# Attention of a three-stage fp32 kernel: who makes the first biases and the low parts of q and k, and in which order q, k and v are loaded

### What does this kernel compute?

```python
# 2 batches, 8 heads, S = 768, head dim 64; n_global = 8, n_local = 96
scores = scale * q @ k.T                       # per head
keep = (key < n_global) | (0 <= rel < n_local)
scores = where(keep, scores - slope[h] * dist, -1e9)
a = exp(scores - max); a = a / (sum(a) + 1e-9)
x = a @ v
...
# mixer: u = x + (x.T @ U @ V).T;  x = u + relu(u @ w_ch1) @ w_ch2
# experts: 8 of them, top-1 by gate, with the previous token's expert kept where a local gate says so
#          out = p * (relu(x @ w1[e]) @ w2[e])
```

### Which lines change?

The distances are computed before the low parts of the first pair's first pieces. The biases of heads 0 and 1 are made by ScalarE (Copy with a scale), right after the distances; GpSimd makes those of heads 2 to 7 in one row ahead of all its splits. The low part of q of pairs 1 to 7 moves from VectorE to GpSimd, behind the two steps for k; `parts` now counts three per pair. The rest of the first pair is rounded on ScalarE after the exponentials of group 0, and its low parts, the one for k too, are subtracted on VectorE after the scores of group 1. The first piece of k is loaded from ScalarE's queue. In the loop of loads, q and k of pair n+2 are issued before v of pair n+1, and the loads of U and V move from the start into the loop.

Left out of the diff: the semaphores' declarations (`bias_first` for `q_lo`), and the same counts in the path for other limits, which these inputs do not take.

```diff
...
@@ -302,6 +302,9 @@
         def dve_copies(g):
             return g + 1 - act_copies(g)
 
+        def slope(h):
+            return -(2.0 ** (-8.0 * (h + 1) / H)) / SCALE
+
         def late_enough(eng, sem_, value):
 
             if value > 0:
@@ -1092,34 +1094,36 @@
             def load_v(n):
                 sp.dma_start(vs[n % 2][:, :], vw[n, :, :]).then_inc(v_in[n % 2], 16)
 
+            def load_consts():
+                sp.dma_start(u_sb[:, :, :, :], moe_U).then_inc(const_in, 16)
+                sp.dma_start(v_raw[:, :], moe_V).then_inc(const_in, 16)
+
             sp.dma_start(q_raw[0][:, :, 0:WIN], qT[0, :, :, 0:WIN]).then_inc(qk_first, 16)
-            sp.dma_start(k_raw[0][:, :, 0:FIRST], kT[0, :, :, 0:FIRST]).then_inc(qk_first, 16)
             load_qk(0)
             load_v(0)
             load_qk(1)
-            sp.dma_start(u_sb[:, :, :, :], moe_U).then_inc(const_in, 16)
-            sp.dma_start(v_raw[:, :], moe_V).then_inc(const_in, 16)
             with sp.If(path(sp)):
                 for n in range(PAIRS):
+                    if n + 2 < PAIRS:
+                        if n == 0:
+                            sp.wait_ge(lo_first, 4)
+                        late_enough(sp, parts, 3 * n)
+                        load_qk(n + 2)
                     if n + 1 < PAIRS:
                         late_enough(sp, pv_done, TB * n)
                         load_v(n + 1)
-                    if n + 2 < PAIRS:
-                        if n == 0:
-                            sp.wait_ge(lo_first, 3)
-                        sp.wait_ge(parts, 2 * n + 1)
-                        late_enough(sp, q_lo, n)
-                        load_qk(n + 2)
+                    if n == 1:
+                        load_consts()
                     if n % 2:
                         load_raw(sp, n // 2)
             with sp.Else():
                 for i in range(2):
                     sp.wait_ge(qk_in[i], 32)
                 sp.wait_ge(v_in[0], 16)
-                sp.wait_ge(parts, 1)
-                sp.wait_ge(lo_first, 3)
+                sp.wait_ge(lo_first, 2)
                 sp.wait_ge(dist_done, 1)
                 full_sp(sp)
+                load_consts()
                 for k in range(RAW):
                     load_raw(sp, k)
 
@@ -1163,11 +1167,9 @@
                     if n == 0:
                         pe.wait_ge(lo_first, 2)
                     else:
-                        pe.wait_ge(parts, 2 * n + 1)
-                        pe.wait_ge(q_lo, n)
+                        pe.wait_ge(parts, 3 * n)
                 if g == 2:
-                    pe.wait_ge(lo_first, 3)
-                    pe.wait_ge(parts, 1)
+                    pe.wait_ge(lo_first, 4)
                 late_enough(pe, scored, 2 * g - 2)
                 start = GLOB if t == 0 else (t - 1) * STEP + 2 * GLOB
                 for h in range(2):
@@ -1227,14 +1229,17 @@
         @block.scalar
         def _(act):
             act.dma_start(limits[:, :], limits_of).then_inc(limits_in, 16)
+            act.dma_start(k_raw[0][:, :, 0:FIRST], kT[0, :, :, 0:FIRST]).then_inc(qk_first, 16)
             act.wait_ge(const_ready, 1)
             act.copy(inv[:, 0:2], ones[:, 0:2]).then_inc(table_in, 1)
             act.wait_ge(qk_first, 32)
             act.copy(q_parts[:, 0, :, 0:WIN], q_raw[0][:, :, 0:WIN]).then_inc(hi_first, 1)
             act.copy(k_parts[:, 0, 0, :, 0:FIRST], k_raw[0][:, :, 0:FIRST]).then_inc(hi_first, 1)
-            act.wait_ge(qk_in[0], 32)
-            act.copy(q_parts[:, 0, :, WIN:S], q_raw[0][:, :, WIN:S]).then_inc(hi_first, 1)
-            act.copy(k_parts[:, 0, 0, :, FIRST:SK], k_raw[0][:, :, FIRST:SK]).then_inc(hi_first, 1)
+
+            def split_rest():
+                act.wait_ge(qk_in[0], 32)
+                act.copy(q_parts[:, 0, :, WIN:S], q_raw[0][:, :, WIN:S]).then_inc(hi_first, 1)
+                act.copy(k_parts[:, 0, 0, :, FIRST:SK], k_raw[0][:, :, FIRST:SK]).then_inc(hi_first, 1)
 
             def split_q(n):
                 act.wait_ge(qk_in[n % 2], 32 * (n // 2 + 1))
@@ -1260,11 +1265,16 @@
                          ).then_inc(pt_act, 1)
 
             with act.If(path(act)):
+                act.wait_ge(dist_done, 1)
+                for h in range(2):
+                    act.activation(bias[:, h, :], dist[:, :], ACT.Copy, scale=slope(h)).then_inc(bias_first, 1)
                 for g in range(GROUPS + TURN_LAG):
                     if g >= TURN_LAG:
                         keep_turned(g - TURN_LAG)
                     if g < GROUPS:
                         exponentials(g)
+                        if g == 0:
+                            split_rest()
                         if g % TB == 0 and g // TB + 1 < PAIRS:
                             split_q(g // TB + 1)
             with act.Else():
@@ -1299,27 +1309,23 @@
             link(dve.scalar_tensor_tensor(lim[:, 6:7], nl, float(SPAN + 1), lim[:, 6:7], ALU.is_le, ALU.mult))
             dve.scalar_tensor_tensor(flags[:, 0:1], ng, float(GLOB), lim[:, 6:7], ALU.is_le, ALU.mult).then_inc(path_ready, 1)
 
-            def first_lo(dst, of):
-                dve.tensor_tensor(dst, of, dst.bitcast(F32), ALU.subtract).then_inc(lo_first, 1)
-
-            dve.wait_ge(hi_first, 1)
-            first_lo(q_parts[0:D, 0, :, 0:WIN], q_raw[0][0:D, :, 0:WIN])
-            dve.wait_ge(hi_first, 2)
-            dve.tensor_tensor(k_parts[:, 0, 1, :, 0:FIRST], k_raw[0][:, :, 0:FIRST], k_parts[:, 0, 0, :, 0:FIRST].bitcast(F32),
-                              ALU.subtract).then_inc(lo_first, 1)
-
             out_of_reach = -MASKED * 2.0 ** 8
             link(dve.tensor_scalar(key, key, ng, out_of_reach, ALU.is_ge, ALU.mult))
             link(dve.scalar_tensor_tensor(reach, rel, nl, far, ALU.is_ge, ALU.max))
             link(dve.scalar_tensor_tensor(reach, reach, out_of_reach, rel, ALU.mult, ALU.add))
             dve.scalar_tensor_tensor(dist[:, :], key, nl, reach, ALU.max, ALU.min).then_inc(dist_done, 1)
-            dve.wait_ge(hi_first, 3)
-            first_lo(q_parts[0:D, 0, :, WIN:S], q_raw[0][0:D, :, WIN:S])
-
-            def split_q(n):
-                dve.wait_ge(q_hi, n)
-                dve.tensor_tensor(q_parts[0:D, n % 2, :, :], q_raw[n % 2][0:D, :, :], q_parts[0:D, n % 2, :, :].bitcast(F32),
-                                  ALU.subtract).then_inc(q_lo, 1)
+            def split_lo_of(dst, hi, of, count):
+                dve.wait_ge(hi_first, count)
+                dve.tensor_tensor(dst, of, hi.bitcast(F32), ALU.subtract).then_inc(lo_first, 1)
+
+            cut = q_parts[0:D, 0, :, 0:WIN]
+            split_lo_of(cut, cut, q_raw[0][0:D, :, 0:WIN], 1)
+            split_lo_of(k_parts[:, 0, 1, :, 0:FIRST], k_parts[:, 0, 0, :, 0:FIRST], k_raw[0][:, :, 0:FIRST], 2)
+
+            def split_rest():
+                cut = q_parts[0:D, 0, :, WIN:S]
+                split_lo_of(cut, cut, q_raw[0][0:D, :, WIN:S], 3)
+                split_lo_of(k_parts[:, 0, 1, :, FIRST:SK], k_parts[:, 0, 0, :, FIRST:SK], k_raw[0][:, :, FIRST:SK], 4)
 
             def score(g):
                 n, t = divmod(g, TB)
@@ -1329,8 +1335,10 @@
                 late_enough(dve, exped, 2 * (g - 2))
                 for h in range(2):
                     head = 2 * n + h
-                    if t == 0 and head < H:
-                        dve.wait_ge(bias_ready, head + 1)
+                    if t == 0 and head < 2:
+                        dve.wait_ge(bias_first, head + 1)
+                    elif t == 0 and head < H:
+                        dve.wait_ge(bias_ready, head - 1)
                     dve.tensor_tensor_reduce(TS[g % 3][:, h, 0:w], score_bank[2 * (g % 2) + h][:, 0:w],
                                              bias[:, head % H, col], -SCALE, 3.0e38, ALU.add, ALU.min,
                                              low[:, g, h:h + 1]).then_inc(scored, 1)
@@ -1362,8 +1370,8 @@
                 for g in range(GROUPS + HALF + 2):
                     if g < GROUPS:
                         score(g)
-                        if g % TB == 2 and g // TB + 1 < PAIRS:
-                            split_q(g // TB + 1)
+                        if g == 1:
+                            split_rest()
                     if 0 <= g - TURN_LAG < GROUPS:
                         keep_turned(g - TURN_LAG)
                     if g >= TB and g % HALF == 0 and g - WEIGH_LAG < GROUPS:
@@ -1394,7 +1402,7 @@
             pool.iota(key[:, P + SPAN:2 * P], [[1, GLOB]], base=0, channel_multiplier=0,
                       allow_small_or_imprecise_dtypes=True).then_inc(dist_ready, 1)
             for h in range(H):
-                last = pool.memset(slopes[:, h:h + 1], -(2.0 ** (-8.0 * (h + 1) / H)) / SCALE)
+                last = pool.memset(slopes[:, h:h + 1], slope(h))
             last.then_inc(dist_ready, 1)
             pool.affine_select(out=ident[:, :], in_=ident[:, :], compare_op=ALU.not_equal, fill=1.0, base=0,
```

(23 more changed lines are left out.)

### What does the profiler show before the change?

How to read it: one execution, slowest core, us unless ns; L and a number is a source line. 1 busy time by engine, 2 the same in 40 slices (tenths; PEclk the granted TensorE clock), 3 DMA queues, 4 the chain that set the end, 5 groups by cost and what they waited for, 6 DMA issues and landing times.

```text
span 659.4 us, 9503 instructions
## 1 busy us (share of the span) xinstructions
PE 595.0 (90%) x3238; PEld 520.5 (79%) x3239; DVE 288.5 (44%) x569; ACT 240.8 (37%) x398; POOL 103.9 (16%) x124
## 2 busy tenths in 40 slices
PE   1799898899999999999999999547899998999995
PEld 1799897499998989899899999435688786887884
DVE  3787876554322122211212111773757257475521
ACT  2787686333211111111111111504546256365321
POOL 4966730000000000000000000001111221112121
PEclk9999989999999999999999999757899998999999
DMA  8475640443111000100001000534866348574210
GB/s 296 153 294 228 248 167 2 141 147 128 59 38 49 1 1 0 49 1 0 1 1 48 1 1 0 176 125 129 276 218 203 124 130 287 191 249 156 92 40 27
DMA packets 24627, 73.78 MB, mean 112 GB/s; under 512 B 2783, under 2 KB 3311, under 8 KB 24592
## 3 DMA queue, kind: packets, MB, share of 16 engines
q1 hardware_dynamic: 21856, 65.70, 28.5%
q0 software_dynamic: 2592, 7.62, 3.5%
q10 hardware_dynamic: 144, 0.00, 0.0%
HBM read 67.02 MB, written 7.08 MB: 112 GB/s over the span
## 4 chain that ended last, share of the span: by engine, by line
PE 80%; issue 5%; DMA 5%; DVE 4%; POOL 3%; ACT 2%; SPq 0%; POOLq 0%; DVEq 0%; ACTq 0%
PE bank L454 64%; PE bank L917 3%; DMA q_raw<-in_qT_dram 2%; PE bank L1175 2%; POOL k_parts L1411 2%; PE bank L1209 2%; PE bank L498 2%; DMA raw<-in_w_dram 2%; PE bank L1187 2%; PE bank L1208 1%; ACT hs L972 1%; PE bank L517 1%; PE bank L526 1%; DVE wbuf L599 1%; PE bank L861 1%
## 5 line engine op out<-in xcount | busy, mean ns | idle before, releaser
L454 PE MATMUL bank<-uT,wbuf 128*128 128x384 f32 x768 | 144.9, 337 | 1.4 <-DVE uT L684 1.4
L454 PE MATMUL bank<-wbuf,hid 128*128 128x512 f32 x576 | 145.1, 396 | 0.0
L454 PEld LDWEIGHTS bank<-uT,wbuf 128*128 128x128 f32 x768 | 136.2, 188 | 6.9 <-DVE uT L684 1.6
L719 DVE SCALAR_TENSOR_TENSOR hid<-bank,hid 128x384 fp32r<-128x384 f32 x64 | 35.7, 558 | 208.4 <-ACT hid L661 208.4
L454 PEld LDWEIGHTS bank<-wbuf,hid 128*128 128x128 f32 x576 | 106.0, 188 | 20.6 <-issue 0.8
L661 ACT ACTIVATE hid<-bank 128x384 fp32r<-128x384 f32 x64 | 31.5, 492 | 226.2 <-PE bank L454 226.2
L454 PE MATMUL bank<-wbuf,xT 128*128 128x512 f32 x360 | 92.3, 407 | 1.7 <-DVE xT L1002 1.7
L454 PE MATMUL bank<-wbuf,hT 128*128 128x512 f32 x360 | 86.3, 395 | 0.0
L599 DVE TENSOR_TENSOR wbuf<-raw,wbuf 128x1024 fp32r<-128x1024 f32 x64 | 75.4, 1222 | 23.9 <-ACT wbuf L595 23.6
L454 PEld LDWEIGHTS bank<-wbuf,xT 128*128 128x128 f32 x360 | 69.1, 196 | 16.1 <-issue 2.1
L595 ACT CAST wbuf<-raw 128x1024 fp32r<-128x1024 f32 x64 | 64.5, 1048 | 41.9 <-DMA raw<-in_w_dram 20.5
(11 more groups left out here) (169 smaller groups left out, 564.6 us busy)
## 6 DMA issues: line engine op xcount, KB each, us to landing
raw<-in_w_dram SPq DMA_DIRECT2D x64, 512.0 KB, 4.9
raw<-in_w_ch_dram SPq DMA_DIRECT2D x16, 512.0 KB, 3.9
k_raw<-in_kT_dram SPq DMA_DIRECT2D x7, 960.0 KB, 6.5
vs<-in_vw_dram SPq DMA_DIRECT2D x8, 715.0 KB, 4.4
q_raw<-in_qT_dram SPq DMA_DIRECT2D x7, 768.0 KB, 8.0
mixed<-x SPq DMA_DIRECT2D x12, 256.0 KB, 2.1
k_raw<-in_kT_dram SPq DMA_DIRECT2D x1, 640.0 KB, 6.1
q_raw<-in_qT_dram SPq DMA_DIRECT2D x1, 512.0 KB, 7.2
```

The costliest lines, as they stand in the source:

```text
L454: last = pe.matmul(dst, lhs[a], rhs[b_], start=start and i == 0, stop=stop and i == 2)
L719: dve.scalar_tensor_tensor(hid[i % 2][:, 1, :], bank[3 + i % 2][:, 0:BN], 0.0, hid[i % 2][:, 0, :].bitcast(F32), ALU.max, ALU.subtract).th ...
```

### How long did it take before?

| | before |
|---|---|
| time, median of 3 (us) | 662.35 (661.35 to 673.05) |
| profiled execution: time / span (us) | 661.35 / 659.4 |
| TensorE busy | 595.0 us, 90% |
| VectorE / ScalarE / GpSimd busy | 288.5 / 240.8 / 103.9 us |
| GpSimd busy, 0 to 105 us | 62.6 us |
| TensorE busy in 0:10, 10:20, 20:25, 25:30 us | 2.08, 1.98, 3.63, 4.03 us |
| granted clock, 75:90 us | 0.89 |
| GpSimd: two biases at 15.91 us / cast of k at 17.46 us | 1.63 / 1.79 us |

### What happened to the run time?

The edit saved 1.9% of the run time.

| | before | after |
|---|---|---|
| time, median of 12 runs each (us) | 671.05 (661.35 to 678.54) | 654.06 (650.69 to 655.86) |
| ratio after / before | | 0.9812, 95% interval 0.9771 to 0.9853 |
| profiled execution: time / span (us) | 661.35 / 659.4 | 655.54 / 653.2 |
| first score of pair 0 / pair 1 (us) | 16.92 / 28.78 | 9.71 / 26.06 |
| first score of pair 7, last normalisation of attention (us) | 97.12, 110.80 | 88.45, 102.14 |

The kernel is faster, by 1.9% (1.5 to 2.3%). The ratio leaves out the five runs of before that took 673 us or more, as slow ones, which is why it is nearer 1 than the two medians are (those differ by 2.5%). The traced run of before was its fastest of 12, so the two traces differ by 5.8 us only; a second trace of before, among the experiments, shows where its usual run is longer.

What follows compares the result with a forecast made beforehand. TensorE was taken to set attention's pace at 10.18 us a pair, held back by the late start and stalls. Gains of 3.5 us at pair 1 and 6 of stalls, together 9.5, took 662.35 to 653 us, range 648 to 660.

Steps and rivals of the forecast that it cites:

- the early start: Start of attention: pair 0 scores near 9.5 us instead of 16.9, pair 1 is freed near 24 to 25 against 28; 3.5 us gained.
- the forecast 9.5 us: Whole gain, all in attention: 3.5 us at pair 1 and 6 us of stalls.
- the run of 662.35: The time before from which the forecast subtracted 9.5 us to reach 653.
- The stalls: Attention from pair 1's first score to 110.80 us: about 7.4 us above TensorE's pace, most of it to go.
- issued early enough: Attention's later pairs: loads of q and k were taken to come early enough; no size given.
- say 6: Attention after pair 1: the part of the 7.4 us of stalls expected to go, in us.
- The meetings that the prediction named: Attention: VectorE's subtraction for q (5.29 us) and GpSimd's for k (4.28) seem to hold each other up, with scores behind.
- GpSimd's time per pair: Attention, later pairs: cast 1.8, k 4.3 and q 3.4 make 9.6 us of GpSimd against 10.18 of TensorE.
- The forecast's way to the other side: Attention: GpSimd stretched beside VectorE, pair 1 at 27 us, later ones 12.2 us apart, time 666; no separate chance given.
- mixer and experts shift with it: After attention: mixer and experts are untouched and only move earlier with attention's 9.5 us.

### Why the prediction came out right, and where its reasons were wrong

**The main cause.** The order of the loads made the kernel faster. Issuing q and k of pair n+2 ahead of v of pair n+1, and nothing else, took the kernel before to 656.18 us, 0.9841 of before (0.9757 to 0.9925), where the whole change gave 654.06 us and 0.9812 (0.9771 to 0.9853). The whole change with its loads put back to the old order, and with U, V and the first piece of k loaded as before, took 670.94 us, 1.0035 of before. In the trace of before, GpSimd waited 16.2 us for q and k in attention, and 25.9 in a second trace of the same kernel; with the order alone it waited for none.

**What each part is worth.** Attention ended at 110.80 us before, at 104.05 with the order of the loads alone, at 98.81 with the early start added (distances first, the first two biases on ScalarE, the rest of the first pair on VectorE, the loads of U, V and the first piece of k moved), and at 102.14 with the low part of q moved to GpSimd as well. So in these traces the order gave 6.8 us, the early start 5.2, and moving q took 3.3 back: 8.7 in all. One trace of each kernel stands behind these figures, and the second trace of before ended attention at 114.71.

**The time was right for partly wrong reasons.** 653 us were forecast and 654.06 measured. Against the usual run of before, though, the change won more than the forecast 9.5 us: the ratio stands for 1.9%, 12 to 13 us, because the run of 662.35 from which the sum started was the second fastest of before's twelve. In attention it won less, 8.7 us between the traces. That the total came within 1.1 us is in part luck.

**The early start.** Forecast: first score near 9.5 us, pair 1 near 24 to 25 against 28. Measured: 9.71 us, and TensorE on pair 1 at 24.93 against 28.02. Right, though the six biases ended at 15.39 us and not at 14. But most of its worth hangs on the loads: with the early start alone, loads and q as before, the kernel took 665.41 us, 0.9929 of before (0.9817 to 1.0042), and pair 7 scored first at 99.01 us, against 97.12 in one trace of before and 101.03 in the other. With the loads in order it gave the 5.2 us above.

**The stalls: the step that failed.** The prediction put about 7.4 us between pair 1 and the end of attention down to stalls, with VectorE and GpSimd holding each other up as their cause, had them go because GpSimd takes the low part of q over, and passed over the loads with "issued early enough". The size held: between the first scores of pairs 1 and 7 the traces have 68.3 us before and 62.4 after, 5.9 less where "say 6" was forecast. The credit did not. With the whole change, q on GpSimd too, but the loads in the old order, the same stretch took 75.9 us. Chain of waits of the kernel before, through the issue of v, k and q, the landing of q, and GpSimd's steps for pair 3:

```profile
33.45 0.33 SPq L1093
33.88 0.38 SPq L1088
34.30 7.67 DMA q_raw<-in_qT_dram
42.02 1.80 POOL k_parts L1409
43.88 5.69 POOL k_parts L1411
```

The same chain runs from the issue of v at 55.05 us to GpSimd's end at 71.6. The meetings that the prediction named are real, and each stall of before ends with one: for pairs 3, 4 and 5 GpSimd's k took 5.68 to 5.84 us instead of 4.29, and before pair 6 VectorE's q stood in front of the scores. Timeline of before:

```profile
74.24 1.79 POOL L1409 CAST k_parts<-k_raw 128x1920 fp32r<-128x1920 f32 x1 [2.62 <-PE bank L1175]
...
76.11 4.28 POOL L1411 TENSOR_TENSOR k_parts<-k_raw,k_parts 128x1920 fp32r<-128x1920 f32 x1
...
76.76 5.24 DVE L1321 TENSOR_TENSOR q_parts<-q_raw,q_parts 64x1536 fp32r<-64x1536 f32 x1
```

TensorE stood still for 2.48 us, until VectorE had done its scores at 82.74. Pair 6 scored first 14.5 us after pair 5 (72.45, 86.94) where 10.2 is the pace: 4.3 of the 7.3 us that were lost. But what set the two side by side was the late load. GpSimd's cast needs only the scores of pair 4, done at 69.8 us, and q and k of pair 6, so it was these, issued at 66.52 and 66.94, that it got at 74.24, whatever the row names. With the order of the loads alone, q still on VectorE, GpSimd's k was about done when VectorE came, and q took 1.75 or 1.76 us from pair 3 on; q of pairs 1 and 2 took 5.29 and 2.32 us in both kernels. Whether it would have been enough to take the meetings away with the old loads, and add no work to GpSimd, is open. It may be, as an estimate: at 4.29 us k of pair 3 would have been done at 48.2 us, and at its pace TensorE would have come to it at 48.4 (38.96 + 10.18, less the 0.8 between matmul and score).

**Moving q to GpSimd.** It was counted as what removes the stalls. By itself it made the kernel slower, 672.19 us, 1.0081 of before (1.0028 to 1.0134), since it adds 3.4 us to a loop of load and split that had no room for it: two pairs took 25.7 us (first scores at 62.59 and 88.31), where TensorE needs 20.4. Within the whole change it costs as well: with q back on VectorE the kernel took 650.33 us (649.79 to 651.19), and attention ended at 98.81 us instead of 102.14. The gap between those two kernels' medians, 3.7 us, comes from separate series of runs, and the intervals of their ratios overlap; the 3.3 us are read from one trace of each.

**GpSimd's time per pair.** 9.6 us forecast (1.8, 4.3, 3.4). Measured 1.79, 4.29 and 3.46 in the mean, 9.5 us. The forecast's way to the other side, in which VectorE's work stretches them to 12.2 us, did not come about; GpSimd waited for TensorE 4.2 us in all.

**What was missed on the other side.** Attention ended 8.7 us earlier and not 9.5, as pair 1's first score won 2.7 us (28.78 to 26.06) and not 3.5. TensorE was on it 3.1 us earlier, but began with the clock at 0.50 of full speed (1.2 of 2.4 GHz) after its pause of 2.67 us, and pairs 1 and 2 were 11.4 us apart, not 10.2. And "mixer and experts shift with it" missed 1.7 us: the same 24 matmuls at the mixer's start took 12.25 us instead of 10.55, at a lower granted clock. The 5.8 us between the traced runs are those 8.7, less 1.7, less about 1.1 lost later, whose cause is open.

### What carries over to other kernels?

In a queue that is worked in order, put the load whose wait ends first first: here v waited on the weighting of an earlier pair, and q and k, whose buffers had been free for 5 us and more, stood behind it. Before moving work between engines, follow the chain of waits once round the loop of buffers (issue, landing, split, use): work added to an engine on that loop makes it longer, however idle the engine looks over the whole span. And when two operations hold each other up, ask what brought them together; from pair 3 on the loads did here, and putting those right parted them without moving any work.

### What did the runs show of the hardware?

A subtraction on VectorE and one on GpSimd, both reading and writing SBUF, do not slow each other in part: the one that starts second ends late by the time the first still needs. GpSimd from 39.04 to 43.31 us and VectorE from 39.76: VectorE ended at 44.92, 1.61 us after GpSimd, where it needs 1.75 alone. The other way round, in the kernel before, VectorE ran from 43.49 to 45.41 us and GpSimd from 43.88; GpSimd took 5.68 us instead of 4.29. The Trainium skill, "SBUF — State Buffer", section "SBUF: two separate sides", says why: the pair of ports that VectorE shares with GpSimd is "an **exclusive lock**, not a bandwidth split", also for an operation of VectorE with two inputs in SBUF against one of GpSimd that reads SBUF. The traces agree. VectorE's scores, with one input in PSUM, ran at 0.42 us each beside GpSimd's 4.29 us.

The clock after a short pause of TensorE was not the same each time. Between attention and mixer there are 1.79 us without a matmul in all eight traces. Windows of TensorE after it (length, busy, count, granted clock, share of DMA, GB/s), the whole change and then q back on VectorE:

```profile
102.00:106.00 4.00, 2.53 (x3) 0.70 0.01 2
```

```profile
102.00:106.00 4.00, 4.00 (x11) 1.00 0.42 142
```

In the first the clock fell (0.66 in the mean from 105 to 108 us) and the 24 matmuls took 12.25 us; in the second it stayed at full speed (2.4 GHz) and they took 10.55. It stayed in both traces of before too and with the whole change but the old loads (10.55 us each); it fell with the order of the loads alone and with q alone moved to GpSimd (12.25), and with the early start alone (12.02). What decides between the two is open, so up to 1.7 us of any difference between two of these traces may come from it.
